# Attention into two expert layers on one core: 18 tokens per partition for k and q, pack scores with the packs on the partitions, VectorE block transposes in softmax 2, token ranks from TensorE one-hots

## The edit

k and q are loaded with 18 successive tokens of a head on each of 128 partitions (4,608 bytes in one piece, before 1,536), which makes 9 transposes of 128 columns for each of k and q. v stays on 96 partitions, and takes three DMAs. The pack scores are 8 matmuls with the packs as stationary operand; VectorE turns them in blocks of 32 by 32, so that each token has its 32 scores in one row, and turns the exponentials back the same way. The gate logits leave PSUM on their own, so a row of x is 512 numbers instead of 576. Counts and ranks of tokens come from matmuls with triangular and all-one matrices on the one-hots, accumulated in PSUM with the running counts. The high part of the first expert's weights goes to ScalarE. The zeros are made at the start, and the eight zero writes go over two queues.

```diff
-                return src[b, qd * HQ:(qd + 1) * HQ].rearrange("h (p j) d -> p h (j d)", p=SP_)
+                return src[b, qd * HQ:(qd + 1) * HQ].rearrange("h (p j) d -> (h p) (j d)", p=NPK)
...
-                sp.dma_start(v_sb[u % 2][:].rearrange("p h j d -> p h (j d)"), rows(v, u)).then_inc(v_in[u % 2], 16)
+                for c in range(3):
+                    sp.dma_start(v_sb[u % 2][c * NPK:(c + 1) * NPK].rearrange("p h j d -> p h (j d)"), tokens[c]).then_inc(v_in[u % 2], 16)
...
-            for e in range(E):
+            for e in range(E // 2):
                 row = sp.value_load(pad_row[0:1, e:e + 1], min_val=e * REG, max_val=e * REG + N)
                 sp.dma_start(rows_dram[bass.ds(row, P), :], zeros[:]).then_inc(zeroed, 16)
...
             def score_packs(u):
-                for t in range(CJ):
-                    for h in range(HQ):
-                        dst = s2_ps[:, 2 * t:2 * t + 2, h, :]
-                        last = nc.tensor.matmul(dst, qT[u % 2][:, h, t * SP_:(t + 1) * SP_], bd[:, h, :], start=True, stop=True)
+                need(pe, xa_done, u - 1)
+                for h in range(HQ):
+                    for par in range(2):
+                        half, cols = slice(par * D, (par + 1) * D), slice(h * NPK, (h + 1) * NPK)
+                        last = nc.tensor.matmul(ps[cols, S2_AT + par, 0:HALF], pkT[half, cols], kqT[u % 2][half, TT:2 * TT, cols],
+                                                start=True, stop=True)
                 last.then_inc(s2_full, 1)
...
+            def ranks(b):
+                pe.wait_ge(oh_done, b + 1)
+                need(pe, rank_read, b)
+                dst = ps[0:SP_, RANK_AT, 0:(J + 1) * E]
+                oh_ = oh[b % 2]
+                nc.tensor.matmul(dst, ident[0:SP_, 0:SP_], base[:].unsqueeze(1).to_broadcast([SP_, J + 1, E]), start=True, stop=False)
+                nc.tensor.matmul(dst[:, 0:J * E], lower[:], oh_[:].rearrange("p j e -> p (j e)"), start=False, stop=False)
+                for j in range(J):
+                    last = nc.tensor.matmul(dst[:, (j + 1) * E:], ones[:], oh_[:, j, :].unsqueeze(1).to_broadcast([SP_, J - j, E]),
+                                            start=False, stop=(j == J - 1))
+                last.then_inc(rank_full, 1)
...
+            pe.wait_ge(wg_in, 16)
+            for it in range(UNITS + 2):
+                if it < UNITS:
+                    score_keys(it)
+                if 1 <= it <= UNITS:
+                    turn_pk(it - 1)
+                    gate_packs(it - 1)
+                if it >= 5 and it % 2 == 1:
+                    ranks((it - 5) // 2)
+                if it + 1 < UNITS:
+                    turn_k(it + 1)
+                if 1 <= it <= UNITS:
+                    score_packs(it - 1)
+                if it + 1 < UNITS:
+                    turn_kq(it + 1)
+                if it < UNITS:
+                    turn_a1(it)
+                if it >= 2:
+                    mix_packs(it - 2)
+                if it < UNITS:
+                    mix_values(it)
+                if it + 1 < UNITS:
+                    turn_q(it + 1)
...
+                nc.vector.transpose(a2[:].rearrange("p a t n -> p a (t n)"), ps[:, S2_AT:S2_AT + 2, 0:HALF]).then_inc(s2_read, 1)
+                nc.vector.reduce_max(m2[:], a2[:], AX.X).then_inc(m2_done, 1)
+                nc.vector.tensor_tensor(a2[:], a2[:], m2[:].unsqueeze(3).to_broadcast([P, 2, TT, NPK]), ALU.subtract).then_inc(shift_done, 1)
+                nc.vector.transpose(a2T[:].rearrange("p a t n -> p (a t n)"), a2[:].rearrange("p a t n -> p (a t n)")).then_inc(a2t_done, 1)
...
+            for it in range(UNITS + 3):
+                if it < UNITS:
+                    max_keys(it)
+                if it >= 3:
+                    out_x(it - 3, 0, xa_done)
+                if it >= 5 and it % 2 == 1 and it < UNITS + 2:
+                    positions((it - 5) // 2)
+                if 2 <= it <= UNITS + 1:
+                    turn_packs(it - 2)
+                if 1 <= it <= UNITS:
+                    turn_scores(it - 1)
+                if it >= 4 and it % 2 == 0:
+                    experts(it // 2 - 2)
+                if 1 <= it <= UNITS:
+                    max_packs(it - 1)
+                    shift_packs(it - 1)
+                if it < UNITS:
+                    sum_keys(it)
+                if 2 <= it <= UNITS + 1:
+                    sum_packs(it - 2)
+                    out_logits(it - 2)
+                    out_x(it - 2, 2, xb_done)
...
+            for b in range(B):
+                if b >= 1:
+                    scatter(b - 1, 0)
+                sum_logits(b)
+                if b >= 1:
+                    scatter(b - 1, J // 2)
+                if b < EARLY - 1:
+                    round_low(b)
```

More of the change, by code:

```diff
@@ L16 @@
 NPK = 32
+E = 8
 SP_ = 96
@@ L19 @@
 HQ = 4
-PW = 2 * D
-XH = D + 8
-XC = XH + 1
+TB = S // NPK
+TT = TB // 2
+XC = D + E + 1
 XS = XC + 1
-PX = D + XS
-XR = H * XH
+PX = D + XC
 XBUFS = 4
+PC = 6 * P // 2
 UNITS = B * H // HQ
@@ L30 @@
 EPS = 1e-9
-E = 8
 DM = H * D
@@ L87, in build @@
         one = sb("one", [P, 1])
+        zeros = sb("zeros", [P, DM])
         s_col = sb("s_col", [P, 1])
@@ L371, in _, with round_low @@
             nc.gpsimd.iota(eoff[:], [[REG, E]], base=0, channel_multiplier=0, allow_small_or_imprecise_dtypes=True)
-            nc.gpsimd.memset(run[:, 0, :], 0.0)
-            nc.gpsimd.memset(cum[:], 0.0).then_inc(consts, 1)
+            nc.gpsimd.memset(base[:], 0.0)
+            nc.gpsimd.memset(zeros[:], 0.0).then_inc(zeros_done, 1)
+            def round_low(n):
+                pool.wait_ge(hi_done, n + 1)
+                nc.gpsimd.tensor_tensor(part(0, 1, n * CH, CH), raw[n % 2][:], part(0, 0, n * CH, CH), ALU.subtract).then_inc(conv, 1)
             def split(c_, n, buf):
@@ L383, in sum_logits @@
             def sum_logits(b):
[L385 to L388, removed]
+                pool.wait_ge(xlg_done, 2 * b + 2)
+                heads = lgx[:, b % 2]
+                nc.gpsimd.tensor_tensor(lg4[:], heads[:, 0:4, :], heads[:, 4:8, :], ALU.add).then_inc(lgt, 1)
@@ L389, in sum_logits @@
                 pool.wait_ge(lgt, 2 * b + 1)
-                nc.gpsimd.tensor_tensor(lg2[:], lg4[:, :, 0:2, :], lg4[:, :, 2:4, :], ALU.add).then_inc(lgt, 1)
+                nc.gpsimd.tensor_tensor(lg2[:], lg4[:, 0:2, :], lg4[:, 2:4, :], ALU.add).then_inc(lgt, 1)
                 pool.wait_ge(lgt, 2 * b + 2)
[L392 to L418, removed]
+                nc.gpsimd.tensor_tensor(lg[:, b * J:(b + 1) * J, :].rearrange("p j e -> p (j e)"), lg2[:, 0, :], lg2[:, 1, :],
+                                        ALU.add).then_inc(lg_done, 1)
@@ L419, in scatter @@
+            def scatter(b, j0):
                 pool.wait_ge(pos_done, b + 1)
-                for j in range(J):
+                for j in range(j0, j0 + J // 2):
                     nc.gpsimd.indirect_dma_start(rows_dram, bass.IndirectOffsetOnAxis(ap=pos_i[:, b * J + j:b * J + j + 1], axis=0),
-                                                 x_rows[:, b % XBUFS, j].rearrange("p h c -> p (h c)"), None).then_inc(x_sent[b % XBUFS], 16)
-                if b < B - 1:
-                    step(nc.gpsimd.tensor_tensor(cum[:], cum[:], cnt[:], ALU.add))
@@ L427, in _ @@
-            pool.wait_ge(consts, 3)
-            split(0, 0, 0)
+                                                 x_rows[:, b % XBUFS, j], None).then_inc(x_sent[b % XBUFS], 16)
+            pool.wait_ge(zeros_done, 1)
             for b in range(B):
+                if b >= 1:
+                    scatter(b - 1, 0)
                 sum_logits(b)
                 if b >= 1:
-                    scatter(b - 1)
-                count(b)
-                if b + 1 < EARLY:
-                    split(b + 1, b + 1, 0)
@@ L436, in _ @@
-            scatter(B - 1)
+                    scatter(b - 1, J // 2)
+                if b < EARLY - 1:
+                    round_low(b)
+            scatter(B - 1, 0)
+            scatter(B - 1, J // 2)
             for sent in x_sent:
                 pool.wait_ge(sent, BATCH_DMA * B // XBUFS)
-            for n in range(EARLY, 2 * NCH):
+            pool.wait_ge(conv, EARLY + 2)
+            for n in range(EARLY + 2, 2 * NCH):
                 split(n % NCH, n, WBUF)
@@ L490, in turn_p @@
                 pe.wait_ge(p_twice, 1)
-                for g in range(UNITS // 4):
+                for g in range(4):
                     for i in range(4):
-                        last = nc.tensor.transpose(ps[:, S2 + g, i * P:(i + 1) * P],
-                                                   p_all[:, 4 * g + i, :, :].rearrange("p a d -> p (a d)"), ident[:])
+                        last = nc.tensor.transpose(ps[:, P_AT[g], i * P:(i + 1) * P],
+                                                   p_twice_sb[:, 4 * g + i, :, :].rearrange("p a d -> p (a d)"), ident[:])
@@ L525, in turn_q @@
-            def turn_q(u, pair, bank, full):
```

(126 more changed lines are left out.)

387 lines of the change are left out of this document (161 added, 226 removed).

## The program it belongs to

```python
# q, k, v: (8, 8, 576, 64) float32; p: (8, 8, 32, 64)
def sm_attn(qq, kk, vv):
    s = scale * np.matmul(qq, kk.transpose(0, 1, 3, 2))
    s = s - np.max(s, axis=-1, keepdims=True)
    a = np.exp(s)
    a = a / (np.sum(a, axis=-1, keepdims=True) + 1e-09)
    return np.matmul(a, vv)
p_packed = sm_attn(p, k, v)            # softmax 1: 32 packs over 576 keys
x = sm_attn(q, p_packed, p_packed)     # softmax 2: 576 tokens over 32 packs
x = x.transpose(0, 2, 1, 3).reshape(4608, 512)
logits = x @ w_gate                    # 8 experts, the first maximum wins
y[mask_e] = gate * (np.maximum(x[mask_e] @ w1[e], 0) @ w2[e])
r = np.maximum(y @ w_in, 0.0)
out = (s * (r * r) + b) @ w_out
```

## The kernel as it stood

| what | us |
|---|---|
| median of three runs | 1607.78 (1605.76 to 1609.9) |
| the profiled execution's own time, and its span | 1605.52, and 1603.8 |
| first transposes of k of unit 1, and of unit 15, on TensorE | 25.0, and 177.5 |
| last mixing matmuls of attention end | 201.0 |
| first row of x scattered for the last batch | 224.6 |
| first matmul of the expert stage | 247.5 |
| TensorE busy in 200 to 240 us | 1.8 of 40 |
| TensorE busy in 260 to 600 us | 340 of 340 |

### Its profile

One profiled execution on the slowest core, in us unless ns is written; L12 is line 12 of the kernel. 1 busy time (PEld: TensorE's weight loads), 2 busy tenths in 40 slices (PEclk: granted clock), 3 DMA queues, 4 the chain that ended last, 5 costly groups with the idle time before them and its releaser, 6 DMA issues.

```text
span 1603.8 us, 24870 instructions
## 1 busy us (share of the span) xinstructions
PE 1501.7 (94%) x8930; PEld 1224.4 (76%) x8931; DVE 455.0 (28%) x720; ACT 471.5 (29%) x823; POOL 457.5 (29%) x393
## 2 busy tenths in 40 slices
PE   6998808999999999997899999999999999999998
PEld 5877706888888888885688888888888888888886
DVE  2565631111111111110423223232323223232322
ACT  3555402222222222221223223222322223222222
POOL 1066669673653873601900000000000000000000
PEclk9998858999999999999799999999999999999999
DMA  8899455442432432411300001010100001000000
GB/s 190 204 245 250 141 192 168 131 124 73 138 105 87 147 124 77 132 46 47 105 20 34 13 14 39 7 38 13 39 11 35 13 13 39 7 33 0 27 0 27
DMA packets 97295, 126.22 MB, mean 79 GB/s; under 512 B 50656, under 2 KB 69088, under 8 KB 96096
## 3 DMA queue, kind: packets, MB, share of 16 engines
q1 hardware_dynamic: 42080, 84.44, 17.8%
q10 hardware_dynamic: 49216, 21.05, 4.8%
q0 software_dynamic: 5952, 20.06, 4.1%
HBM read 90.76 MB, written 34.77 MB: 78 GB/s over the span
## 4 chain that ended last, share of the span: by engine, by line
PE 92%; POOL 2%; issue 2%; DVE 1%; DMA 1%; SPq 1%; ACT 1%; ACTq 0%; DVEq 0%; POOLq 0%
PE psum L674 18%; PE psum L676 18%; PE psum L675 18%; PE psum L754 8%; PE psum L756 8%; PE psum L755 8%; PE psum L576 2%; PE psum L718 2%; PE psum L529 1%; PE psum L742 1%; PE psum L683 1%; PE psum L614 1%; PE psum L595 1%; PE psum L512 1%; PE psum L564 1%
## 5 line engine op out<-in xcount | busy, mean ns | idle before, releaser
L1189 DVE SCALAR_TENSOR_TENSOR s_r_r<-r_relu,s_col 128x512 f32<-128x512 f32 x144 | 111.3, 773 | 456.9 <-ACT r_relu L963 456.9
L674 PE MATMUL psum<-weights_split,gT_hi 128*128 128x512 f32 x576 | 231.1, 401 | 2.1 <-DVE gT_lo L1191 2.1
L754 PE MATMUL psum<-yT_hi,weights_split 128*128 128x512 f32 x576 | 228.4, 397 | 1.4 <-issue 1.4
L676 PE MATMUL psum<-weights_split,gT_lo 128*128 128x512 f32 x576 | 228.6, 397 | 0.0
L379 POOL TENSOR_TENSOR weights_split<-weights_raw,one 128x1024 fp32r<-128x1024 f32 x80 | 153.4, 1918 | 263.1 <-PE psum L676 236.1
L755 PE MATMUL psum<-yT_lo,weights_split 128*128 128x512 f32 x576 | 228.5, 397 | 0.0
L756 PE MATMUL psum<-yT_hi,weights_split 128*128 128x512 f32 x576 | 228.4, 396 | 0.0
L675 PE MATMUL psum<-weights_split,gT_hi 128*128 128x512 f32 x576 | 228.1, 396 | 0.0
L963 ACT ACTIVATE r_relu<-psum 128x512 f32<-128x512 f32 x144 | 86.0, 597 | 468.4 <-PE psum L756 468.4
L464 POOL DMA_INDIRECT y_gathered<-y_by_slot,tpos x36 | 34.2, 949 | 582.0 <-PE psum L742 580.0
L381 POOL TENSOR_TENSOR weights_split<-weights_raw,weights_split 128x1024 fp32r<-128x1024 f32 x80 | 192.3, 2403 | 6.3
(11 more groups left out here) (154 smaller groups left out, 1866.2 us busy)
## 6 DMA issues: line engine op xcount, KB each, us to landing
weights_raw<-in_moe_w_dram SPq DMA_DIRECT2D x64, 512.0 KB, 3.5
x_slot<-x_by_expert ACTq DMA_DIRECT2D x40, 256.0 KB, 3.1
y_by_slot<-y_slot ACTq DMA_DIRECT2D x40, 256.0 KB, 2.1
k_sb<-in_k_dram SPq DMA_DIRECT2D x16, 576.0 KB, 6.4
q_sb<-in_q_dram SPq DMA_DIRECT2D x16, 576.0 KB, 7.2
v_sb<-in_v_dram SPq DMA_DIRECT2D x16, 576.0 KB, 5.0
out_dram<-out_sb SPq DMA_DIRECT2D x9, 1024.0 KB, 3.9
weights_raw<-in_moe_w_in_dram SPq DMA_DIRECT2D x8, 512.0 KB, 3.0
```

The lines of the kernel that those rows point to most:

```text
L674: nc.tensor.matmul(dst, lhs[0][:, col:col + P], rhs[0], start=first_, stop=False)
L676: return nc.tensor.matmul(dst, lhs[1][:, col:col + P], rhs[0], start=False, stop=last_)
L754: nc.tensor.matmul(ps[:, HFB + f % 2, :], w[0], yT[0][:, k_, :], start=(k_ == 0), stop=False)
L1189: nc.vector.scalar_tensor_tensor(sq[par][:], rel[:], s_col[:], rel[:], ALU.mult, ALU.mult).then_inc(sq_done, 1)
```

## On the chip

Change in run time: -1.5%.

| | before | after |
|---|---|---|
| median, us | 1608.8 (1605.8 to 1609.9) | 1583.7 (1581.5 to 1592.6) |
| the profiled execution's span, us | 1603.8 | 1579.7 |
| first, fifth and last key scores of attention start | 18.2, 65.7, 180.5 | 13.9, 42.2, 162.5 |
| last mixing matmuls end | 201.0 | 185.5 |
| first row scattered for the last batch | 224.6 | 191.7 |

The kernel is faster, with a ratio of 0.985 (0.982 to 0.988): 25.1 us between the medians, where 39 were forecast.

The account below looks back on a forecast made before the run. With TensorE full from 260 us, the start of the first expert matmul was taken to set the time. From 1607.8 us, 21 saved in attention steps and 18 in the tail gave about 1569 us, range 1555 to 1590.

Parts of the forecast that it names:

- Everything from the first expert matmul to the end moves as a block: Expert stage: TensorE is full from 260 us with unchanged work, so everything from 247.5 us on moves forward together.
- TensorE's pack scores fall from 2.2 to 0.65 us, a block transpose costs 0.75: Attention steps: 24 slow matmuls, 2.2 us a step, fall to 0.65; VectorE gains two block transposes at about 0.75 each.
- TensorE is the limit of the old steps, apart from waits for v: Old attention steps: 9.4 us with TensorE the limit, 10.9 on average because of waits for v, up to 3.1 us.
- Larger pieces make the transfers of a unit 8.4 us instead of 9.7, a step averages 9.4: Attention loads: k and q in 4,608-byte pieces cut transfers to 8.4 us a unit; steps average 9.4, saving 21 over 14.
- VectorE becomes the limit, at 7.6 us of work: New attention steps: TensorE left with about 7 us, VectorE limiting at about 7.6 us plus gaps, near 8.2.
- 27 us from the end of attention to the first expert matmul: Tail: 5.5 us to the ranks, 7.4 scatter, 5 landing, 9 first slot; 27 instead of 46, 18 booked as saved.

## Review

### Why the prediction was right in direction, and 14 us too high in gain

**The main cause of the outcome.** (A step of attention is told by its key scores, 16 matmuls of TensorE; a one-hot chain is the row of short VectorE operations that picks each token's expert, in every second step.) The change brings the first expert matmul from 247.5 to 225.6 us, and everything behind it takes about as long as before (1354.1 against 1356.3). The 21.9 us add up from three stretches. Attention ends 15.5 us earlier (last mixing matmuls at 185.5 instead of 201.0). The ranks of the last batch no longer wait for GpSimd's scatter, split and rank arithmetic: from the last mixing matmul to the first scattered row it takes 6.2 us instead of 23.6, 17.4 less, read from the two traces and not undone in a run. From that row to the first expert matmul it takes 33.9 us instead of 22.9, 11.0 more. What kept the gain below the forecast is shown by runs: GpSimd's arithmetic on the weights held VectorE up, beside the one-hot chains of attention and again ahead of the expert stage. With one wait that keeps GpSimd's low parts (a subtraction of 2.37 us on each chunk of weights) behind VectorE's last operation before the exponentials the first expert matmul came 8.2 us earlier, with one that keeps its split of the second expert's weights behind VectorE's work on each token's slot row 6.6, and with both 13.6. The kernel with both took 1573.1 us, which closes 10.6 of the 14.7 us between the measured 1583.7 and the forecast 1569.

**"Everything from the first expert matmul to the end moves as a block": held, within 2.2 us.** 21.9 us at that matmul are 24.1 at the end of the span.

**"TensorE's pack scores fall from 2.2 to 0.65 us, a block transpose costs 0.75": held.** At the full level they took 0.72 us instead of 2.25, and a block transpose 0.77 to 0.78. The second to fourth step of the new kernel, ahead of the first one-hot chain, take 7.2 to 7.5 us; undisturbed steps of the old one take 9.1 to 9.4.

**"TensorE is the limit of the old steps, apart from waits for v": failed.** It was the limit of the undisturbed steps only. With two thirds of the pack scores left out of the old kernel, 1.45 us a step, the last key scores came at 181.8 us, no earlier. With the loads of v left out they came at 159.0: the transfers set the average of 10.8 us. The rows that were taken for waits for v, up to 3.1 us, are pauses in the middle of a series of 48 matmuls, behind its only waits. In all six kernels with the new order of TensorE's instructions a pause comes at the same place of the program, after 45 of the 48 matmuls of the eighth unit's values; with the pack scores issued twice the pauses lie elsewhere. TensorE was waiting for its own instructions: in the traces of all eleven kernels it has 63 pauses of over 0.5 us between 20 and 190 us that no semaphore explains (11 more, which stand ahead of a whole series of 48 mixing matmuls of softmax 2 and its waits, are not counted), and each of them ends 1.2 to 1.7 us after a 16 KB packet of the instruction queue has landed. In the old kernel the pauses up to 59.84, 82.06, 102.64, 132.55 and 155.59 us follow packets that landed at 58.56, 80.63, 101.28, 131.13 and 154.04. How late such a packet comes goes with the loads: without the loads of v one pause of 0.6 us is left, and the granted clock from 40 to 160 us is 1.00 instead of 0.92. That the packets waited behind the loads is read from this; their fetching wasn't varied. The profile's instruction queue moved 35 packets with 0.57 MB, 16 KB each. The Trainium skill, Runtime: NRT & Kernel Launch, Instruction fetch mechanics, says that instructions come by DMA in blocks of 16 KiB, and that the cost of crossing from one to the next is mostly hidden. The packet size agrees; the cost was not hidden here, as the pauses of over 0.6 us sum to 10.0 us before the change and to 12.6 after it.

**"Larger pieces make the transfers of a unit 8.4 us instead of 9.7, a step averages 9.4": wrong reason, and 0.5 us a step too good.** The loads did become cheaper, 284 GB/s of busy time instead of 248, but with the pieces cut back to 1,536 bytes they still ran at 275 and no time was lost (last key scores at 162.2). The step averaged 9.9 us from the first to the last key scores, against 10.8. But the gain is not spread over the steps, and that the sum came near is in large part luck. Of the 18 us at the last key scores 4.3 are an earlier start, which the forecast didn't have, and 19.1 were won in the first four steps: there the new kernel ran at TensorE's full level and the old one mostly at the half (16 matmuls in 0.71 against 1.21 us). In the eleven steps behind, where the forecast saw 1.5 us saved in each, the new kernel is slower, 10.9 us a step against 10.4 (10.6 with GpSimd's low parts held back), and gives 5.6 us back, with a granted clock of 0.83 from 40 to 160 us against 0.92. Why it keeps the rest of its lead is open. The old kernel with a third of its pack scores was 8.8 us ahead at the fifth key scores and lost all of it. The old one started earlier, without TensorE's wait for the small loads, was 2.3 us ahead there and behind at the end (187.0); as it fell back to the half level after one step, it doesn't show what a start at the full level would have kept. The layout on 128 partitions, the three transfers of v and the loads asked for earlier remain.

**"VectorE becomes the limit, at 7.6 us of work": failed as a rule for all steps.** One more VectorE operation of 0.75 us in each step, 12 us in all, cost 1.3 us from the first to the last key scores, while a second round of pack scores moved the last ones by 7.5 us. VectorE's chain leads only in the steps with a one-hot chain, going by the traces. There the forecast priced each small operation by its old 0.20 us, and the compare took up to 2.62, as GpSimd now does its 2.37 us of rounding just then. In the old kernel GpSimd waited for the one-hots before it split, and the compare took 0.20 to 0.32.

**"27 us from the end of attention to the first expert matmul": the term that missed most, with 40.1.** It had been 46.5, so the stretch saved 6.4 us and not the 18 that were booked (46.5 less 27 would be 19.5). The ranks came in 6.2 us (5.5 forecast) and the scatter took 7.2 (7.4). The landing took 8.7 us instead of 5, in a stretch where 1.8 MB of zeros and a weight chunk were sent too; whether these held it up was not tested. The first slot took 18.0 instead of 9: its tile was in SBUF by 212.7 us, but VectorE, working in order, made the low part of x only after the gate and row arithmetic, at 224.6. Of that, 6.6 us were GpSimd's hold, by the run that took it away.

### What to carry to other kernels

When work moves between VectorE and GpSimd, don't price the moved operations by their old durations: look at which of the two will be running arithmetic on SBUF beside which chain, and let GpSimd's long operations wait for a point where VectorE's next work reads PSUM or reduces. A stage whose engines look like the limit may be set by its transfers; leaving one load out shows it in one run. When TensorE pauses in the middle of a matmul series, compare the pause with the packets of the instruction queue before booking it as a wait for data. Compare two kernels step by step and not by the average of their steps: a lead won in the first steps says nothing on the later ones, and may be given back.

### What the runs showed of the hardware that was not expected

- A VectorE operation with two SBUF inputs waits for the end of a GpSimd arithmetic operation on SBUF: 0.20 us became up to 2.62 for a compare of 96x48, 0.50 became 2.22 for 96x336. An addition of a constant to 96x48 was held too, 1.70 us instead of 0.18; a reduction of 96x48 beside the same GpSimd operation took 0.15. GpSimd's operations in the same stretch took up to 2.16 and 2.48 us instead of 1.89 and 2.37.
- A VectorE block transpose of 128x576 in float32 takes 0.77 us from SBUF and 0.78 from PSUM, as much as a reduction over the same tile.
- TensorE can pause for 0.6 to 5.5 us, mostly in the middle of a series of matmuls, and goes on 1.2 to 1.7 us after a 16 KB instruction packet has landed, in 63 of 63 pauses. The pauses of 2.7 us and more in the two kernels compared fell where the DMA engines' share was 0.78 to 1.04; those of 1.3 to 2.0 us lay in stretches with a share of 0.02 to 0.19, with the packet landed by 0.7 us into the pause. With the share at 0.72 instead of 0.89 from 40 to 160 us one of 0.6 us was left.
- Loads onto 96 partitions ran at 248 GB/s of busy time, mixed ones with k and q on 128 at 275, in pieces of the same size (with v in three transfers and smaller scatters as well, not told apart).
